# Filling the first expert window: the last batch's rows by one-hot products, the others by a gather made earlier, and the token lists by scatters

**Profiler page.** One profiled execution on the slowest core, in us unless ns is written; L12 is line 12 of the kernel. 1 busy time (PEld: TensorE's weight loads), 2 busy tenths in 40 slices (PEclk: granted clock), 3 DMA queues, 4 the chain that ended last, 5 costly groups with the idle time before them and its releaser, 6 DMA issues.

```text
span 767.8 us, 14714 instructions
## 1 busy us (share of the span) xinstructions
PE 753.4 (98%) x5368; PEld 702.0 (91%) x5370; DVE 481.4 (63%) x931; ACT 276.5 (36%) x501; POOL 76.3 (10%) x106
## 2 busy tenths in 40 slices
PE   9999989999999999999999999999999999999996
PEld 6888868999999999999899999999999999999994
DVE  5678886677576676666567777547654555544371
ACT  3554543465464554533132333211321221221021
POOL 2000022101101110100011100301110030111003
PEclk9999999999999999999999999999999999999999
DMA  9999837397788789697732767775444576444402
GB/s 174 235 229 252 227 110 225 107 366 265 253 310 288 238 299 313 209 352 280 304 130 78 264 260 292 294 291 203 155 188 152 191 258 236 170 173 172 171 1 82
DMA packets 116629, 168.81 MB, mean 220 GB/s; under 512 B 63980, under 2 KB 83471, under 8 KB 116559
## 3 DMA queue, kind: packets, MB, share of 16 engines
q1 hardware_dynamic: 111149, 156.90, 60.6%
q0 software_dynamic: 4176, 10.92, 4.4%
q10 hardware_dynamic: 1234, 0.07, 0.1%
HBM read 131.34 MB, written 36.54 MB: 219 GB/s over the span
## 4 chain that ended last, share of the span: by engine, by line
PE 91%; DVE 3%; SPq 2%; issue 1%; ACT 1%; DMA 1%; POOLq 0%; POOL 0%; DVEq 0%; ACTq 0%
PE pz L2113 34%; PE po L2138 19%; PE py L2058 14%; PE pu L2047 9%; PE pu L2029 3%; PE pscore L1802 2%; PE pout L1872 2%; PE pu L2037 2%; PE pq L1825 1%; SPq L583 1%; DMA k_in<-in_k_dram 1%; PE pk L1825 1%; PE pstate_bank L1858 1%; PE px L1999 1%; PE pq L1790 1%
## 5 line engine op out<-in xcount | busy, mean ns | idle before, releaser
L2113 PE MATMUL pz<-x_hi,w_hi 128*128 128x384 f32 x504 | 170.2, 338 | 0.2 <-DVE u L1661 0.2
L2113 PE MATMUL pz<-x_hi,w_lo 128*128 128x384 f32 x504 | 169.9, 337 | 0.0
L2113 PE MATMUL pz<-x_lo,w_hi 128*128 128x384 f32 x504 | 169.5, 336 | 0.0
L1661 DVE TENSOR_TENSOR u<-pz,p 128x384 f32<-128x384 f32 x72 | 40.1, 558 | 115.9 <-PE pz L2113 115.9
L2113 PEld LDWEIGHTS pz<-x_hi,w_hi 128*128 128x128 f32 x504 | 94.5, 188 | 3.2 <-DVE u L1661 0.6
L2113 PEld LDWEIGHTS pz<-x_lo,w_hi 128*128 128x128 f32 x504 | 94.7, 188 | 0.7
L2113 PEld LDWEIGHTS pz<-x_hi,w_lo 128*128 128x128 f32 x504 | 94.6, 188 | 0.0
L1084 ACT COPY p<-pz 128x384 f32<-128x384 f32 x36 | 17.3, 481 | 212.2 <-PE pz L2113 212.2
L2138 PE MATMUL po<-wo_hi,g_hi 128*128 128x512 f32 x216 | 84.2, 390 | 0.0
L2138 PE MATMUL po<-wo_hi,g_lo 128*128 128x512 f32 x216 | 84.2, 390 | 0.0
L2138 PE MATMUL po<-wo_lo,g_hi 128*128 128x512 f32 x216 | 84.1, 389 | 0.0
(11 more groups left out here) (266 smaller groups left out, 1313.4 us busy)
## 6 DMA issues: line engine op xcount, KB each, us to landing
land<-in_moe_w_dram SPq DMA_DIRECT2D x64, 512.0 KB, 7.6
w_hi<-bilinear_weights SPq DMA_DIRECT2D x31, 896.0 KB, 4.6
w_lo<-bilinear_weights SPq DMA_DIRECT2D x31, 896.0 KB, 6.9
bilinear_weights<-w_hi SPq DMA_DIRECT2D x12, 896.0 KB, 10.1
bilinear_weights<-w_lo SPq DMA_DIRECT2D x12, 896.0 KB, 11.3
wo_land<-in_moe_w_out_dram SPq DMA_DIRECT2D x18, 512.0 KB, 3.9
q_in<-in_q_dram SPq DMA_DIRECT2D x32, 128.0 KB, 3.2
k_in<-in_k_dram SPq DMA_DIRECT2D x32, 128.0 KB, 3.4
```

The source lines that it names most:

```text
L1661: nc.vector.tensor_tensor(dst, pz[n % 2][:, 0:T], more, ALU.add).then_inc(z_kept_dve, 1)
L2113: ins = nc.tensor.matmul(pz[n % 2][:, 0:T], w, m, start=(k in FRESH and j == 0 and i == 0), stop=(j == DH2 - 1 and i == 2), skip_group_che ...
```

**Timings so far.**

| | before |
|---|---|
| median of 3 runs | 769.31 us (769.31 to 770.47) |
| profiled execution | 769.75 us |
| its span | 767.8 us |
| TensorE busy | 753.4 us, 98% of the span |
| VectorE busy | 481.4 us, 63% |
| ScalarE busy | 276.5 us, 36% |
| GpSimd busy | 76.3 us, 10% |
| chain that ended last, TensorE's share | 91% |

**Computes.**

```python
# attention with decay, 4 batches of 576 tokens -> x of 2304 tokens x 512
e_idx = np.argmax(x @ w_gate, axis=1)              # one of 8 experts for each token
for e in range(E):
    mask = e_idx == e
    h = np.maximum(x[mask] @ w1[e], 0.0)
    out[mask] = gate_w[mask, None] * eom[mask, e, None] * (h @ w2[e])
# then, for all tokens
out = (out @ w_a) * (out @ w_b) @ w_out
```

**Modification.** The slot of a token is now its expert's base plus its rank, whole numbers from one product more (`base_of`). GpSimd scatters each chunk's token numbers straight to DRAM at these slots (`store_tokens`). Every window's token numbers are read back from there (`load_tokens`) before its rows are gathered; token 0 stands for "none", and row 0 of the row table is zeros. For the first window the lists of batches 0 to 2 are read, and their rows gathered, while the last batch's attention still runs. The last batch's rows stay on chip: ScalarE and GpSimd or VectorE split them, VectorE compares each token's slot with the column numbers (`in_column`), and 40 matmuls of 320 columns add them to the transposed early rows in the same PSUM banks. The products of zeros after the attention, the slot matmuls and the turned slot table are gone. VectorE's last two weight splits and the gate values move into the first window.

```diff
-    NB = -(-N // R)
-    NS = E * NB
-    NSLOT = NS + WB
+    SPAN = -(-(N + R) // (4 * P)) * (4 * P)
+    NSLOT = E * SPAN + WB * P
...
-            def gather_window(n):
...
+            def store_tokens(t):
+
+                r = ROWS[t % C]
+                pool.indirect_dma_start(slots_dram, bass.IndirectOffsetOnAxis(ap=slot_of[0:r, t:t + 1].bitcast(u32), axis=0),
+                                        token[0:r, t:t + 1], None).then_inc(token_stored, 16)
+
+            def load_tokens(n):
+
+                slot = 0
+                if not (isinstance(n, int) and n == 0):
+                    slot = pool.value_load(win_slots[0:1, bass.ds(n, 1)], min_val=0, max_val=E * SPAN)
+                pool.dma_start(tokens_now[0:R, :], slots_dram[bass.ds(slot, WB * R), :].rearrange("(i r) one -> r (i one)", r=R),
+                               allow_slow_non_contiguous=True).then_inc(tokens_in, 16)
+                pool.wait_ge(tokens_in, n * 16 + 16)
...
+            def gather_window(n, to, rows, landed):
+
+                nc.gpsimd.tensor_copy(slots_now[0:R, :], tokens_now[0:R, :]).then_inc(slot_now, 1)
...
+            pool.wait_ge(token_stored, 16 * (B - 1) * C)
+            load_tokens(0)
+            for c in range(C):
+                pool.wait_ge(x_stored[c], 16 * B)
+            pool.wait_ge(zero_stored, 16)
+            gather_window(0, x_early, x_dram[0:1 + (B - 1) * S, :], x_first)
+
             for c in range(TOGETHER):
-                nc.gpsimd.tensor_scalar(in_row[:, (B - 1) * C + c, :], row[:], rows[:, c:c + 1], None,
-                                        ALU.is_equal).then_inc(placed_late, 1)
+                pool.wait_ge(late_hi_done, c + 1)
+                nc.gpsimd.tensor_tensor(late_lo[:, c, :], x_tok[:, c, :], late_hi[:, c, :], ALU.subtract).then_inc(late_lo_pool, 1)
...
             def body(e, s, b, first):
 
+                load_tokens(b + 1)
                 pool.wait_ge(xb_turned, b * DC + DC)
                 pool.sem_inc(alone_pool, 1)
-                gather_window(b + 1)
+                gather_window(b + 1, x_blk, x_dram, [x_in] * WB)
...
+            def find_column(c, rank):
+
+                r = ROWS[c]
+                nc.vector.tensor_scalar(in_column[0:r, c, :], column[0:r, :], rank[0:r, :], None,
+                                        ALU.is_equal).then_inc(column_ready, 1)
...
+            def early_rows(d):
+
+                for i in range(WB):
+                    nc.tensor.matmul(py[d][:, i * R:(i + 1) * R].bitcast(f32r), x_early[0:R, i, d * P:(d + 1) * P], ident_r[0:R, 0:R],
+                                     is_transpose=True, start=(i == 0), stop=False, skip_group_check=True)
+
+            def late_rows(c, d, part, last=False):
+
+                r = ROWS[c]
+                return nc.tensor.matmul(py[d][:, 0:W0], part[0:r, c, d * P:(d + 1) * P], in_column[0:r, c, :],
+                                        start=False, stop=last, skip_group_check=True)
...
-            wait_busy(2)
+            early_rows(0)
+            late_ready(0)
+            late_rows(0, 0, late_hi)
+            low_ready(0)
+            late_rows(0, 0, late_lo)
+            late_ready(1)
+            late_rows(1, 0, late_hi)
             turn_x(B - 1, C - 1)
             pe.wait_ge(hot_ready, B + 1)
             rank().then_inc(last_ranked, 1)
-            for t in range(11):
-                place(t)
...
+            for c in range(TOGETHER, C):
+                late_ready(c)
+            for d in range(DC):
+                for c in (C - 2, C - 1):
+                    late_rows(c, d, late_hi)
+                for n, c in enumerate((C - 1, C - 2)):
+                    if d == 0:
+                        pe.wait_ge(late_lo_dve, n + 1)
+                    last = late_rows(c, d, late_lo, n == 1)
+                last.then_inc(xb_turned, 1)
+            pe.wait_ge(x_ready, NT)
             pe.wait_ge(starts_ready, 1)
-            place_rest()
-            wait_busy(4)
...
-            nc.tensor.transpose(pq[:, 0, :], slots_f[:, 0:P], ident[:])
-            nc.tensor.transpose(pq[0:NSLOT - P, 1, :], slots_f[:, P:NSLOT], ident[:]).then_inc(slots_turned, 1)
-            wait_busy(3)
```

More of the change, by code:

```diff
@@ L17, in retention_table, with expert_plan @@
     return np.stack([q, k], 1)[..., order].reshape(chunk, 2, chunks * heads).astype(np.float32)
-def expert_plan(experts, blocks, widths, step, tokens):
+def expert_plan(experts, span, widths, step, tokens):
     import numpy as np
@@ L265, in retention_moe_bilinear @@
         x_tok = sb("x_tok", [P, C, D], on=phase)
+        late_hi = sb("late_hi", [P, C, D], f32r, on=phase)
+        late_lo = sb("late_lo", [P, C, D], f32r, on=phase)
+        x_early = sb("x_early", [P, WB, D], f32r, on=phase)
+        column = sb("column", [P, W0], on=phase)
+        in_column = sb("in_column", [P, C, W0], f32r, on=phase)
         q_in = sb("q_in", [P, C, D], on=phase)
@@ L313, in retention_moe_bilinear @@
         y_out = sb("y_out", [P, DC, W], on=phase2)
-        pu = [ps(f"pu{i}", [P, 512], on=phase2) for i in range(NPU)]
-        py = [ps(f"py{i}", [P, 512], on=phase2) for i in range(DC)]
-        px = ps("px", [P, 512], on=phase2)
+        banks = {name: ps(name, [P, 512], on=phase2) for name in ("py3", "pu0", "pu1", "pu2", "py1", "py2", "py0", "px")}
+        pu = [banks[f"pu{i}"] for i in range(NPU)]
+        py = [banks[f"py{d}"] for d in range(DC)]
+        px = banks["px"]
         phase2.close()
@@ L323, in retention_moe_bilinear @@
         o_sb += [sb(f"o_sb{i}", [P, D]) for i in range(2, PT)]
+        po = [ps("po0", [P, D])]
         pz = [ps(f"pz{i}", [P, 512]) for i in range(2)]
-        po = [ps(f"po{i}", [P, D]) for i in range(PT)]
+        po += [ps(f"po{i}", [P, D]) for i in range(1, PT)]
         pgate = po[PT - 1]
@@ L396, in retention_moe_bilinear @@
         rank_read = sem("rank_read")
[L397 to L407, removed]
+        none_ready = sem("none_ready")
+        none_stored = sem("none_stored")
+        zero_stored = sem("zero_stored")
+        slot_ready = sem("slot_ready")
+        token_stored = sem("token_stored")
+        tokens_in = sem("tokens_in")
+        column_ready = sem("column_ready")
+        late_hi_done = sem("late_hi_done")
+        late_lo_pool = sem("late_lo_pool")
+        late_lo_dve = sem("late_lo_dve")
         starts_ready = sem("starts_ready")
         cols_ready = sem("cols_ready")
-        slots_ready = sem("slots_ready")
+        gates_made = sem("gates_made")
         gates_turned = sem("gates_turned")
@@ L686, in store_ids @@
                 col = sp.value_load(win_cols[0:1, bass.ds(b, 1)], min_val=0, max_val=N)
-                slot = sp.value_load(win_slots[0:1, bass.ds(b, 1)], min_val=0, max_val=NS)
+                slot = sp.value_load(win_slots[0:1, bass.ds(b, 1)], min_val=0, max_val=E * SPAN)
                 sp.wait_ge(ids_stored, b * 16 + 16)
@@ L690, in store_ids @@
                 sp.dma_start(ids_dram[:, bass.ds(col, WIDTH[e])],
-                             slots_dram.rearrange("(one j) r -> one (j r)", one=1)[:, bass.ds(slot * R, WIDTH[e])]).then_inc(ids_stored, 16)
+                             slots_dram.rearrange("n one -> one n")[:, bass.ds(slot, WIDTH[e])]).then_inc(ids_stored, 16)
             def store_y(e, b):
@@ L830, in _ @@
                                                   fill=1.0, base=0, pattern=[[1, P]], channel_multiplier=-1))
-            for m, pattern, base, mul in ((rev, [[-1, E]], E, 0), (row, [[1, P]], 0, 0), (slot_no, [[1, NS]], -E * NB, 0),
+            for m, pattern, base, mul in ((rev, [[-1, E]], E, 0), (base_of, [[SPAN // P, E]], 0, 0), (column, [[1, W0]], 0, 0),
                                           (win_no, [[1, NW1]], 0, 0), (win_col, [[STEP * R, NW1]], 0, 0)):
@@ new lines, in gather_window @@
+            def gather_window(n, to, rows, landed):
+                nc.gpsimd.tensor_copy(slots_now[0:R, :], tokens_now[0:R, :]).then_inc(slot_now, 1)
+                pool.wait_ge(slot_now, n + 1)
+                pool.sem_inc(alone_pool, 1)
+                for i in range(WB):
+                    pool.indirect_dma_start(to[0:R, i, :].bitcast(f32), None, rows,
+                                            bass.IndirectOffsetOnAxis(ap=slots_now[0:R, i:i + 1].bitcast(u32), axis=0)
+                                            ).then_inc(landed[i], 16)
@@ new lines, in _ @@
+            pool.wait_ge(none_stored, 16)
+            for b in range(B - 1):
+                pool.wait_ge(slot_ready, b + 1)
+                for c in range(C):
+                    store_tokens(b * C + c)
+            pool.wait_ge(token_stored, 16 * (B - 1) * C)
+            load_tokens(0)
+            for c in range(C):
+                pool.wait_ge(x_stored[c], 16 * B)
+            pool.wait_ge(zero_stored, 16)
+            gather_window(0, x_early, x_dram[0:1 + (B - 1) * S, :], x_first)
+            for c in range(TOGETHER):
+                pool.wait_ge(late_hi_done, c + 1)
```

(170 more changed lines are left out.)

198 lines of the change are left out of this document (50 added, 148 removed).

**After the run.** Change in run time: +5.1%.

The changed kernel took 809.43 us (median of 4, 806.17 to 812.72) against 769.78 us (median of 4, 769.31 to 770.47) for the kernel before: ratio 1.0514, 95% interval 1.0463 to 1.0566. It is slower by 39.7 us, where 5 to 6 us less were forecast. The profiled execution took 812.72 us.

What follows compares the result with a forecast made beforehand. TensorE was taken to bound the kernel nearly everywhere outside the change. The first matmul past the opening ones moves from 126.96 to about 121.3 us, 5.6 us less; with 0.2 off for friction, 763.9 us, range 762.3 to 767.0.

Steps and rivals of the forecast that it cites:

- what is saved between the attention and the first expert window should last to the end: Whole kernel: TensorE bounds it nearly everywhere outside the change, so the 5.6 us saved there stay saved.
- The rival: Token lists read in 4-byte pieces: TensorE waits 3 us for window 1, 0.4 us for a dozen later; 772; slower 0.05.
- Early rows in time: Before the first window: slot table and three gathers leave the path; no TensorE wait for early rows was counted.
- The few matmuls ahead of the last chunk's turn delay that by about 0.3 us: End of the attention: of 40 added matmuls, the few before the last chunk's turn delay it by about 0.3 us.
- The stretch from the last rank to the first matmul past the opening ones: Between attention and first window's later matmuls: its end moves from 126.96 to about 121.3 us, 5.6 us less.
- the 31 matmuls of the late rows behind the last rank: On TensorE after the last rank: they fill waits, take 4.7 us to about 114, and end just before the starts.
- the window starts: Plan after the last rank (109.42 us): starts come near 114.4 us, and the first window begins at 115 to 115.5.
- VectorE's h_lo: First window: operations ahead of it on VectorE last to about 120.3 to 121 us; opening matmuls to about 120.8.

**Why the prediction was wrong.**

**Main cause: the scatters of the token numbers.** The change writes each token's number to a DRAM table with 20 scatters of 64 to 128 four-byte writes at neighbouring addresses, five for each batch. The prediction counted nothing for them: its step "what is saved between the attention and the first expert window should last to the end" took the attention ahead of that stretch for unchanged. Instead the product that ranks the last tokens started at 152.7 us, where it had started at 108.9. The changed kernel took 809.4 us; with the scatters left out it took 772.2 us. With the same scatters into a packed table that nobody reads it took 803.7 us, and with 64 bytes between the entries 780.2 us (one execution each). So most of it is the packing, and not the four bytes, the number of rows or the readers: 23.5 of the 31.5 us that the unread, packed table costs go with the distance alone. The cost came in two ways. While packed writes were under way, other transfers were slow: from 48 to 60 us the core moved 92 GB/s on average, where the kernel before moved 251. The loads of q and k for the next chunks came late, and TensorE stood 7.2 us and then 8.2 us in the attention, each time with a granted clock of 0.50 behind it. And the writes landed late themselves, which held up the early rows (below). What in the memory or the engines makes neighbours slow is not shown. With 16 bytes between them the kernel took 790.7 us, in between; a block of tens of bytes in which writes hold each other up would fit, but spacing also spreads the table over more memory, and no run tells the two apart.

The Trainium skill, "DMA: Bandwidth & Descriptors", section Specifications, gives 512 bytes as the least transfer for the full rate and says that the engine reads, modifies and writes below that. In these runs the size alone sets no price: four bytes each took 803.7 us or 780.2 us by where they fell, and 512 bytes each took 779.2 us.

**The rival was the wrong one.** The prediction's way to the slower side was the reading of every window's token list in 4-byte pieces, at 772 us. Past the first window that reading cost TensorE 0.8 us, one wait for the second window's rows; later windows never waited for theirs. The writes of the same table were what cost.

**Early rows in time: wrong, and a consequence.** The prediction had no wait for them. The lists of batches 0 to 2 may be read only when the last of the 15 scatters has landed, and the early rows gathered after that. In the changed kernel that scatter landed 16.2 us after its issue. TensorE waited 14.0 us for the early rows, and still 6.8 us with entries 64 bytes apart, against 0.7 us without scatters. So this wait is part of the scatters' cost even where they slow no other transfer. A gather that starts "earlier" stands behind a longer chain of its own.

**"The few matmuls ahead of the last chunk's turn delay that by about 0.3 us": wrong in size.** The turn is the last chunk's products that lead to its tokens' ranks. In the changed kernel the wait for the early rows stood there and covered all else, so this is read from the kernel without scatters. There the last chunk's final attention products started at 106.06 us and its turn at 109.87 us, 3.8 us between, where the kernel before had 1.25 (104.61 to 105.86). The larger part of it was GpSimd's subtraction for the low parts. VectorE's hot_sum, an addition of 8 columns, took 2.55 us beside it, the column comparison came late, TensorE idled, and its clock fell to 0.50 for the matmuls ahead of the last rank. With the subtraction gone hot_sum took 0.17 us, the last rank came 3.3 us sooner, and the time was 769.99 us against 772.17, a gain that is not clear of noise. What was left between the attention products and the turn was 2.2 us, 0.7 us of it the wait for the early rows. The last rank, at 110.84 us, was still 2.0 us later than before the change; 1.1 us of that lies ahead of these products and is not explained. The Trainium skill, "SBUF — State Buffer", section "SBUF: two separate sides", says that a VectorE instruction with two SBUF inputs and a GpSimd instruction that reads SBUF exclude each other, and the later one waits for the other's end. The trace agrees: hot_sum, with two such inputs, ended 0.03 us after the last of the three subtractions, so it was held over more than one of them, and ranks_x just ahead of it, with one input in PSUM, took its usual 0.17 us.

**The stretch from the last rank to the first matmul past the opening ones: right in sum, with luck in one term.** The forecast was that 18.1 us become 12.4 (121.3 less 108.87 us), a gain of 5.6; measured were 12.61 us, a gain of 5.5. But the 31 matmuls of the late rows behind the last rank were to take 4.7 us and end just before the window starts; they took 6.2 us and ended after them. The last 16, those of the last two chunks (128 and 64 rows), took 0.49 us a pair, where 0.30 was counted; why is not shown. Their last pair started at 158.6 us, the starts were written at 158.1 us, and ScalarE's split of the last columns came behind the matmuls. So the first window began 7.1 us after the last rank instead of 6.1 to 6.6. The sum held because it had some 0.5 us of room for VectorE's h_lo at the end of the opening matmuls, which took up most of this.

**"Should last to the end": partly wrong as well.** Of the profiled difference, 0.8 us is lost by the end of the expert windows, 1.3 us in the bilinear stage, whose cause isn't settled, and 2.7 us behind the last output product. Even without scatters and subtraction, the first matmul past the opening came at 123.46 us, 3.5 us sooner than before, and the time was the same as before (ratio 1.0015): 0.9 us went in the windows, 0.9 us in the bilinear stage and 1.1 us behind the last output product.

**What to carry to other kernels.**

A scatter of single words to neighbouring DRAM addresses is to be priced by the transfers that it holds up and by what waits for its landing, not by its bytes: ask what else is loading while it drains, and space the entries or write them as whole rows. Here spacing was tried in a table that nobody reads, and 8.0 us of the cost were left; what wider reads of a spaced table cost, no run shows. Work moved to an idle engine can hold up a short instruction elsewhere that shares a path with it, so look at what sits beside it in time, above all in front of a chain such as the last rank. A saved stretch is worth its forecast only when the stages ahead of it stay as they were, so those need a line in the sum too.

**What the runs showed of the hardware that was not expected.**

- Spacing alone, one execution each: 20 scatters of 4-byte writes, into a table that nobody reads, gave 803.7, 790.7 and 780.2 us at 4, 16 and 64 bytes between neighbours; 512 bytes for each token gave 779.2 us; none at all gave 772.2 us (median of 10, 770.1 to 777.0).
- In the first two stalls of the changed kernel the DMA share reads 1.18 to 1.28 while 59 to 118 GB/s are moved (stretches from 50 to 60 and 85 to 90 us); in the kernel before, the hardware queue's share reads 1.08 at 251 GB/s (48 to 60 us). A busy transfer engine is no sign of bytes moved.
- An 8-column VectorE operation took 2.55 us beside GpSimd's subtractions, and 0.17 us without them.
- The time from the last output product's start to the end of the span was 7.9 us before, 9.0 us in both kernels without scatters, and 10.2 to 10.6 us in all five with 20 scatters, though the scatters are over 600 us earlier. What happens there is not shown.
